# Rolling the steady passes of an attention and feed-forward kernel into hardware loops

## The diff under test

Each `for` over the passes in the middle becomes a loop that the engine runs itself (`Fori`): the code of a pass is there once, a compare and branch at its end goes back to its start, and the loop's variable is in a register. The counts in waits and the offsets of addresses that depend on the pass are then computed by register instructions. The attention loops of PE, ACT, DVE and POOL make 6 passes each. In each feed-forward layer the loops of PE, ACT and DVE make 2 passes each, but for one of DVE that makes 1. SP's loops make 13 (attention), 7, 6 and 6 passes.

```diff
--- before.py
+++ after.py
@@ -284,7 +284,7 @@
         sp.wait_ge(k_ready, 2)
         load_k(1)
         loads(0)
-        for i in range(1, PAIRS - 2):
+        with sp.Fori(1, PAIRS - 2) as i:
             loads(i)
         loads(PAIRS - 2, more_keys=False)
         loads(PAIRS - 1, more_queries=False, more_keys=False)
@@ -389,7 +389,7 @@
 
         turn(0, 0, first=True)
         turn(1, 1)
-        for d in range(1, PAIRS // 2 - 1):
+        with pool.Fori(1, PAIRS // 2 - 1) as d:
             for u in range(2):
                 turn(d * 2 + u, u)
         turn(PAIRS - 2, 0, more_keys=False)
@@ -526,7 +526,7 @@
                 tile_scores(0, 0, 0, 0, k_groups=3, q_groups=1)
                 tile_scores(1, 0, 0, 1, [0])
         two_pairs(0, first=True)
-        for d in range(1, PAIRS // 2 - 1):
+        with pe.Fori(1, PAIRS // 2 - 1) as d:
             two_pairs(d)
         two_pairs(PAIRS // 2 - 1, last=True)
         for half in range(2):
@@ -611,7 +611,7 @@
             if n == len(FIRST) - 1:
                 tile_exp(0, 0, 0, 0)
         two_pairs(0, first=True)
-        for d in range(1, PAIRS // 2 - 1):
+        with act.Fori(1, PAIRS // 2 - 1) as d:
             two_pairs(d)
         two_pairs(PAIRS // 2 - 1, last=True)
         for half in range(2):
@@ -710,7 +710,7 @@
                 tile_max(0, 0)
         tile_max(1, 1)
         two_pairs(0, first=True)
-        for d in range(1, PAIRS // 2 - 1):
+        with dve.Fori(1, PAIRS // 2 - 1) as d:
             two_pairs(d)
         two_pairs(PAIRS // 2 - 1, last=True)
         reciprocals(PAIRS, 1)
@@ -812,14 +812,14 @@
         load1(0, 0)
         sp.wait_ge(*ends["q_raw_free"])
         load1(1, 1)
-        for i in range(1, C1 // 2):
+        with sp.Fori(1, C1 // 2) as i:
             for e in range(2):
                 load1(i * 2 + e, e)
-        for c in range(0, C2):
+        with sp.Fori(0, C2) as c:
             w1, w2, w3 = (w[:, :, bass.ds(c * P, P)] for w in gate_chunks)
             load(c * 2 + C1, 0, w1, w2)
             load(c * 2 + (C1 + 1), 1, w3, w2_out[bass.ds(c * P, P), :])
-        for m in range(0, TILES1):
+        with sp.Fori(0, TILES1) as m:
             for sub, (kept, count) in enumerate(((out_act_done, m * 2 + 1), (out_dve_done, m + 1),
                                                  (out_act_done, m * 2 + 2))):
                 sp.wait_ge(kept, count)
@@ -955,12 +955,12 @@
                         second2(tile - 1, f - LAG2 + C2)
 
         two_tiles1(0, first=True)
-        for d in range(1, TILES1 // 2):
+        with pe.Fori(1, TILES1 // 2) as d:
             two_tiles1(d)
         for f in range(C1 - LAG1, C1):
             second1(TILES1 - 1, f)
         two_tiles2(0, first=True)
-        for d in range(1, TILES1 // 2):
+        with pe.Fori(1, TILES1 // 2) as d:
             two_tiles2(d)
         second2(TILES1 - 1, C2 - 1)
 
@@ -1020,11 +1020,11 @@
 
         act.wait_ge(halves_done, 2)
         two_tiles1(0, first=True)
-        for d in range(1, TILES1 // 2):
+        with act.Fori(1, TILES1 // 2) as d:
             two_tiles1(d)
         keep_y(TILES1 - 1)
         two_tiles2(0, first=True)
-        for d in range(1, TILES1 // 2):
+        with act.Fori(1, TILES1 // 2) as d:
             two_tiles2(d)
         keep_out(TILES1 - 1)
 
@@ -1115,11 +1115,11 @@
 
         dve.wait_ge(*ends["all_done"])
         two_tiles1(0, first=True)
-        for d in range(1, TILES1 // 2):
+        with dve.Fori(1, TILES1 // 2) as d:
             two_tiles1(d)
         keep_y(TILES1 - 1)
         two_tiles2(0, first=True)
-        for d in range(1, TILES1 // 2 - 1):
+        with dve.Fori(1, TILES1 // 2 - 1) as d:
             two_tiles2(d)
         two_tiles2(TILES1 // 2 - 1, last=True)
         keep_out(TILES1 - 1)
```

## What the kernel has to compute

```python
q_pool = q.reshape(B, H, S // 2, 2, D).mean(axis=3)
scores = matmul(q_pool, k.transpose(0, 1, 3, 2)) / sqrt(D)
attn = exp(scores - max(scores)); attn = attn / (sum(attn) + 1e-09)
x = matmul(attn, v)                      # to [2304, 512]
h = x @ w_in                             # first layer, d_ff 2048
g = where(h >= 1, h, where(h <= -1, 0, (h + 1) ** 2 / 4))
x = g @ w_out
h = maximum(maximum(x @ w1, x @ w2), x @ w3)   # second layer, d_ff 768
out = h @ w_out2
```

## Where the time went without the edit

| what | value |
|---|---|
| time, median of 3 | 1332.35 us (1330.49 to 1332.42) |
| profiled execution: its time, its span | 1332.42 us, 1330.5 us |
| instructions in the profile | 21329 |
| busy: PE, DVE, ACT, POOL | 1273.5, 864.1, 636.0, 339.3 us |
| mean granted TensorE clock | 0.986 |
| chain that ended last | PE 71%, ACT 18%, DVE 9%, issue 1% |

### One profiled run, no edit

One profiled execution on the slowest core, in us unless ns is written; L12 is line 12 of the kernel. 1 busy time (PEld: TensorE's weight loads), 2 busy tenths in 40 slices (PEclk: granted clock), 3 DMA queues, 4 the chain that ended last, 5 costly groups with the idle time before them and its releaser, 6 DMA issues.

```text
span 1330.5 us, 21329 instructions
## 1 busy us (share of the span) xinstructions
PE 1273.5 (96%) x7876; PEld 1217.9 (92%) x7876; DVE 864.1 (65%) x1712; ACT 636.0 (48%) x1534; POOL 339.3 (26%) x332
## 2 busy tenths in 40 slices
PE   7999999999999999977999999999989999999998
PEld 6989999999999999867899999999979999999997
DVE  6888888888888888869655555555686323323322
ACT  5989898989999898821222222222212000000000
POOL 4244443444444443379100000000363000000000
PEclk9999999999999999988899999999989999999999
DMA  3111111111111111124100000000131000000000
GB/s 116 46 55 54 55 54 55 54 40 43 55 55 55 45 46 37 51 80 132 32 1 1 1 1 1 1 1 0 33 95 32 1 25 1 24 24 1 24 25 24
DMA packets 59141, 49.07 MB, mean 37 GB/s; under 512 B 2977, under 2 KB 48033, under 8 KB 59041
## 3 DMA queue, kind: packets, MB, share of 16 engines
q1 hardware_dynamic: 59040, 47.72, 11.8%
HBM read 42.99 MB, written 4.72 MB: 36 GB/s over the span
## 4 chain that ended last, share of the span: by engine, by line
PE 71%; ACT 18%; DVE 9%; issue 1%; POOL 0%; DMA 0%; SPq 0%; ACTq 0%; POOLq 0%
PE hid L867 29%; PE acc L899 13%; ACT probs L558 8%; PE trans L413 7%; ACT pT_hi L548 6%; PE acc L929 6%; PE scores L456 5%; PE values L475 5%; PE scores L458 4%; DVE excess L1063 2%; DVE own_g L1052 2%; DVE rise L1059 1%; ACT kT L568 1%; ACT value_aux L582 1%; PE trans L424 1%
## 5 line engine op out<-in xcount | busy, mean ns | idle before, releaser
L626 DVE TENSOR_REDUCE neg_max_parts<-scores 128x1 f32<-128x384 f32 x432 | 234.6, 552 | 43.2 <-PE scores L458 29.5
L548 ACT ACTIVATE pT_hi<-trans 128x384 fp32r<-128x384 f32 x432 | 191.1, 491 | 55.5 <-PE trans L413 51.9
L640 DVE TENSOR_TENSOR pT_lo<-trans,pT_hi 128x384 fp32r<-128x384 f32 x432 | 211.9, 546 | 6.8 <-ACT pT_hi L548 5.9
L558 ACT ACTIVATE probs<-scores,neg_max 128x768 f32<-128x768 f32 (+1 forms) x288 | 211.8, 752 | 3.5 <-DVE neg_max L633 3.5
L979 ACT ACTIVATE rise<-hid,halves 128x384 f32<-128x384 f32 x96 | 55.8, 582 | 329.0 <-PE hid L867 234.7
L456 PE MATMUL scores<-kT,qT 128*128 128x384 f32 x480 | 199.2, 415 | 9.8 <-ACT probs L558 9.1
L413 PE MATMUL trans<-ident,probs 128*128 128x128 f32 x1296 | 189.3, 273 | 9.5 <-DVE qT L662 6.4
L413 PEld LDWEIGHTS trans<-ident,probs 128*128 128x128 f32 x1296 | 157.3, 140 | 24.8 <-DVE qT L662 11.4
L867 PE MATMUL hid<-qT,w_slots 128*128 128x384 f32 x936 | 174.2, 340 | 0.0
L867 PE MATMUL hid<-x_hi,w_slots 128*128 128x384 f32 x624 | 168.7, 337 | 0.0
L867 PEld LDWEIGHTS hid<-qT,w_slots 128*128 128x128 f32 x936 | 167.0, 191 | 1.0
(11 more groups left out here) (107 smaller groups left out, 2112.4 us busy)
## 6 DMA issues: line engine op xcount, KB each, us to landing
k_raw<-in_k SPq DMA_DIRECT2D x16, 576.0 KB, 4.3
v_raw<-in_v SPq DMA_DIRECT2D x32, 288.0 KB, 2.8
q_raw<-in_q SPq DMA_DIRECT2D x32, 256.0 KB, 2.9
out<-X SPq DMA_DIRECT2D x18, 256.0 KB, 2.7
q_raw<-in_moe_w_out SPq DMA_DIRECT2D x14, 256.0 KB, 3.1
k_raw<-in_moe_w SPq DMA_DIRECT2D x12, 256.0 KB, 3.1
k_raw<-in_moe_w_in SPq DMA_DIRECT2D x8, 256.0 KB, 2.7
k_raw<-in_moe_w_out SPq DMA_DIRECT2D x8, 256.0 KB, 2.9
```

The costliest lines, as they stand in the source:

```text
L548: act.activation(*tile_places(pT[0], src, t, g), ACT.Copy).then_inc(p_hi_done, 1)
L558: act.activation(probs[:, par, :].rearrange("p (n k) -> p n k", n=GROUPS)[:, ns[0]:ns[-1] + 1], scores[:, bank:bank + len(ns), 0:SB], ACT. ...
L626: dve.tensor_reduce(neg_max_parts[:, par, n:n + 1], scores[:, score_banks(u9)[n], 0:SB], AX_X, ALU.max, negate=True).then_inc(parts_done, 1)
L640: dve.tensor_tensor(*tile_places(pT[1], src, t, g), hi.bitcast(F32), ALU.subtract).then_inc(p_lo_done, 1)
```

## A guess before measuring

The prediction took TensorE to bound every stage the loops touch. It added 27 us for attention, 8 us for the layers and 3 us for register arithmetic: 1332 + 38 = 1370 us; it predicted 1368 us, range 1346 to 1398 us.

## Timing with the edit

The kernel now needs 1.5% more time.

| | before | after |
|---|---|---|
| median (runs) | 1331.63 us (4) | 1351.97 us (4), 1348.19 to 1353.04 |
| profiled execution: time, span | 1332.42, 1330.5 us | 1351.27, 1349.3 us |
| instructions in the profile | 21329 | 24717 |

The changed kernel is slower by 20.3 us. The ratio of after to before is 1.0153, with a 95% interval of 1.0132 to 1.0175.

What follows compares the result with a forecast made beforehand.

Steps and rivals of the forecast that it cites:

- the price of a transfer, 4 us: At each branch back: fetching code again costs about one transfer, 2.7 to 4.3 us from issue to landing, taken as 4 us.
- one case at 1351 us: Attention and layers: if only TensorE's stalls at its branches back counted, at 2.7 us each, the kernel would take 1351 us.
- the step that put a fetch on every TensorE branch: TensorE's loops: a pass fills over four packets, so its start is fetched again at each branch back while the engine stands still.
- the term of 8 us for the layers: Feed-forward layers: TensorE branches back once in each layer and its own stall counts, 2 x 4 = 8 us.
- which engines stall: Attention: ScalarE and VectorE stall near TensorE's moment, overlapping only in part; five branches back at 5.5 us each, 27 us.
- register arithmetic: In front of waits: mostly hidden behind engines that are already busy, 3 us in all.

## Review

### Why the prediction was right in direction and too high in size

I had forecast 1368 us (my sum gave 1370), in a range of 1346 to 1398 us, with 0.88 for slower. The kernel took 1351.97 us against 1331.63 us.

**The main cause.** Of the 20.3 us, 16.0 us are five stalls of VectorE in attention, 3.09 to 3.29 us each, after the branch back of its loop. Some 2.6 us more came over the same five turns. About 1 us of that also came with VectorE's loop written out, so it belongs to the other engines' loops; the rest wasn't taken apart, and a granted clock at half speed for 3.4 us behind three of the stalls may have a share in it. A turn of this loop has 308 instructions. Where it lies in the code packets decides whether its code is moved again in each turn, five packets of 8 KB, while VectorE stands still. With only this loop written out, the kernel took 1331.82 us, ratio 1.000 to before. With only this loop rolled, it took 1354.98 us. With the loop moved to begin at place 180 of a stretch of 256 instructions (it ends at 488) the branch cost 0.3 us, no code was moved in the loop, and the kernel took 1336.29 us, 3.99 us of it a stall on the way in. At place 230 (it ends at 538) the five stalls and the packets were back and it took 1354.49 us.

**Right: what kind of cost it is.** I had said that the change takes away no work, and that it is paid in code fetched behind branches, at about the price of a transfer, 4 us. The stalls were 3.09 to 3.29 us in the changed kernel, and 2.90 to 4.85 us over the runs. The Trainium skill, "Runtime: NRT & Kernel Launch", section "Instruction fetch mechanics", says that a taken branch to a target outside the window of two pages forces a fetch of that page. If a page is 256 instructions, the loops at 180 and 230 agree with it for VectorE, with no stall and with 3.25 us. But VectorE's code came in packets of 8 KB, 128 instructions, and the whole pass came again, not one page.

**Luck: the number, and in part the direction.** I had priced one case at 1351 us, that only TensorE's seven stalls count, at 2.7 us each. The kernel took 1352 us, but TensorE had no such stall. And the range held because this loop happened to lie as it does: with the same instructions in the same order, begun at place 180, the kernel took 1336.29 us, 10 us below the range and 0.45% slower than before.

**Wrong: the step that put a fetch on every TensorE branch.** I counted that a pass of TensorE is over four packets long, and concluded that its start must be fetched again, five times in attention and once in each layer. TensorE went on 0.06 us after each branch back, and the queue that carries its code was quiet from 151.9 to 537.2 us, while a pass of 1188 instructions ran six times (the branches back lie between 154.7 and 448.9 us). A length in packets says nothing without the number that an engine keeps, and I took that number to be small for TensorE without a row for it. I had also read both instruction queues as packets of 16 KB; the row of the second one, 36 packets with 0.29 MB, gives 8 KB. The same section of the Trainium skill gives 512 instructions for most engines and 2048 for TensorE. The trace fits both: TensorE's loops of 1188 and, in the first layer, 1610 instructions weren't fetched again, and VectorE's loop wasn't at 180 and was at 230. How much either engine keeps wasn't measured. So the term of 8 us for the layers wasn't there: the distance to the kernel before was 20.0 us at the end of attention and 19.0 us at the end of the first layer.

**Wrong: which engines stall.** I had TensorE, ScalarE and VectorE stall side by side for 5.5 us a turn, 27 us. ScalarE's pass of 269 instructions and GpSimd's of 112 went on after 0.2 and 0.12 us. One engine stalled, and a turn cost 3.7 us, 18.6 us over five turns. VectorE also had nothing in hand when it branched: its last instruction of the pass, at 158.89 us, follows a wait for its own result, and the branch came 0.1 us behind it. TensorE's branch at 154.67 us came 2.1 us before the last matmul of its pass started (156.73 us). So a fetch by TensorE might have been hidden in part; no run shows that.

**Right: register arithmetic is small.** I gave it 3 us in all. With VectorE's attention loop written out and all others rolled, attention ended 1.4 us later than before, and the total was the same.

### What to carry to other kernels

Before rolling a pass into a loop, count the instructions of each engine's pass, waits and register instructions included, and see in how many code packets it lies where it stands. Take the packets of the engine's own queue (bytes over packets): here 16 KB for TensorE and 8 KB for the others. The price isn't in the number of loops but in the one engine whose pass spills over what that engine keeps. Write that loop out, or shorten or place it, and keep the others: here every other loop could be rolled for nothing, and this one cost 20 us. In the trace the sign of it is not the share of issue, which rose to 4% in a kernel that lost nothing, but a gap put down to issue just behind a compare and branch, with instruction packets that repeat once a turn.

### What the runs showed of the hardware

- The branch back of a loop of 308 instructions on VectorE holds it up for about 0.3 us or for 3.2 us, by where the loop begins: at 180 of 256, 1336.29 us; at 230 of 256, 1354.49 us.
- TensorE ran a loop of 1188 instructions six times with no packet on the queue of its code; a branch back of it took 0.3 us, the step behind it counted in.
- TensorE's code came in packets of 16 KB (65 packets, 1.06 MB), that of the other engines in packets of 8 KB (36 packets, 0.29 MB).
- A stall of VectorE left TensorE idle for 2.90 us, and the granted clock stood at 1.2 GHz for 3.4 us behind three of the five stalls.
- Entering a placed loop by a branch over a gap cost 3.99 and 4.60 us, once.
- A refetch moved five packets of 8 KB in each turn, so the whole pass came again, not only its start.
- With all other engines' code written out, the same five stalls were 3.90 to 4.85 us, against 3.09 to 3.29 us with the others in loops. The reason stays open.
